# Attention pipeline: probability tiles turned three steps behind their scores in place of two

### Which function is being tuned?

```python
B, H, S, D = 4, 8, 576, 64
scores = q @ k.T / sqrt(D)              # per batch and head, then the causal mask
a = exp(scores - scores.max(-1)); a /= a.sum(-1) + 1e-9
local = a @ v
phi = where(x > 0, x, exp(x) - 1) + 1
mem_out = (phi(q) @ M_prev) / (phi(q) @ z_prev + 1e-6)
attn = g * mem_out + (1 - g) * local    # g = sigmoid(beta), per head
x = attn as (2304, 512) tokens
x = moe(x)                              # one expert of 8 per token, hidden 1024
out = moe2(x)                           # all 8 experts, weights P normalized over rows and columns
```

### What does the change do?

On TensorE, in step `s`, the turn is that of `s - 3` and the output that of `s - 4`, or of `s - 5` for a head's first tile. VectorE's copy of the turned tile, ScalarE's copy of a finished head and the routing in the last batch move a step with them. The turn of finished token tiles (`x_turn`) takes the other PSUM bank. Behind the last step one more turn and two more outputs are left over. No instruction is added or dropped.

```diff
@@ x_turn
-                pe.wait_ge(s_ptc, b * len(steps) + s - 2)
+                pe.wait_ge(s_ptc, b * len(steps) + s - 3)
...
-                    mm_ = t_.transpose(pst[:, (s + 1) % 2, cc * P:(cc + 1) * P], xs[:, t, cc * P:(cc + 1) * P], ident[:])
+                    mm_ = t_.transpose(pst[:, s % 2, cc * P:(cc + 1) * P], xs[:, t, cc * P:(cc + 1) * P], ident[:])
@@ TensorE, body
-                    if last and s == 22:
+                    if last and s == 23:
                         first_ranks()
-                    if last and s == 32:
+                    if last and s == 33:
                         first_sources()
-                    if last and s in (19, 24, 34):
-                        pe.wait_ge(s_ro, (19, 24, 34).index(s) + 1)
+                    if last and s in (20, 25, 35):
+                        pe.wait_ge(s_ro, (20, 25, 35).index(s) + 1)
...
-                    if exists(b, last, s - 2, T):
-                        turn(b * T + s - 2, *steps[s - 2])
-
-                    for back_by in (4, 3):
-                        if (back_by == 4) == (steps[s - back_by][1] == 0) and exists(b, last, s - back_by, T):
+                    if exists(b, last, s - 3, T):
+                        turn(b * T + s - 3, *steps[s - 3])
+
+                    for back_by in (5, 4):
+                        if (back_by == 5) == (steps[s - back_by][1] == 0) and exists(b, last, s - back_by, T):
                             output(b * T + s - back_by, *steps[s - back_by], b * H + (steps[s - back_by][0] if s >= back_by else -1))
...
             batches(body)
+            output(NH * NI - 5, *steps[-5], NH - 1)
+            turn(NH * NI - 3, *steps[-3])
+            output(NH * NI - 4, *steps[-4], NH - 1)
             turn(NH * NI - 2, *steps[-2])
@@ ScalarE, body
-                    if steps[s - 4][1] == NI - 1 and exists(b, last, s - 4, T):
-                        copy_out(b * T + s - 4, (h - 1) % H, b * H + (h - 1 if h else -1))
+                    if steps[s - 5][1] == NI - 1 and exists(b, last, s - 5, T):
+                        copy_out(b * T + s - 5, steps[s - 5][0], b * H + (steps[s - 5][0] if s >= 5 else -1))
@@ ScalarE, x_copy
-                a_.activation(turned_x(b, j), pst[:, (s + 1) % 2], ACT.Copy).then_inc(s_gc, 1)
+                a_.activation(turned_x(b, j), pst[:, s % 2], ACT.Copy).then_inc(s_gc, 1)
@@ VectorE, body
-                    if exists(b, last, s - 2, T):
-                        turned(b * T + s - 2, *steps[s - 2])
+                    if exists(b, last, s - 3, T):
+                        turned(b * T + s - 3, *steps[s - 3])
...
-                        first_group(b, s)
+                        first_group(b, s - 1)
...
-                    if s % 10 in (1, 4) and exists(b, last, h - 2, H):
-                        h_ = h - 2 if s % 10 == 1 else h - 1
+                    if s % 10 in (2, 5) and exists(b, last, h - 2, H):
+                        h_ = h - 2
                         weights(b * H + h_, b * PH + h // 2 - 1, h_ % H)
             batches(body)
+            turned(NH * NI - 3, *steps[-3])
             turned(NH * NI - 2, *steps[-2])
```

### What did one profiled run look like?

How to read it: one execution, slowest core, us unless ns; L and a number is a source line. 1 busy time by engine, 2 the same in 40 slices (tenths; PEclk the granted TensorE clock), 3 DMA queues, 4 the chain that set the end, 5 groups by cost and what they waited for, 6 DMA issues and landing times.

```text
span 2091.8 us, 33809 instructions
## 1 busy us (share of the span) xinstructions
PE 2051.7 (98%) x11708; PEld 1869.5 (89%) x11708; DVE 1466.1 (70%) x2795; ACT 878.2 (42%) x1874; POOL 717.7 (34%) x613
## 2 busy tenths in 40 slices
PE   7999989999999999999999999999999999999997
PEld 7899879999998989988988998998998998899896
DVE  7887799776768776656676666666667665665663
ACT  6666665554543333333343433433334333333341
POOL 3343351112242423423452432442444342343242
PEclk9999999999999999999999999999999999999999
DMA  7534238677341212221231222121222122122120
GB/s 247 186 113 135 98 107 280 218 225 241 122 142 51 81 62 60 81 71 52 80 106 55 72 81 61 61 81 61 61 81 92 60 81 69 53 81 77 57 70 31
DMA packets 115337, 211.31 MB, mean 101 GB/s; under 512 B 20976, under 2 KB 20976, under 8 KB 115184
## 3 DMA queue, kind: packets, MB, share of 16 engines
q1 hardware_dynamic: 108496, 187.68, 28.8%
q0 software_dynamic: 6400, 20.98, 2.8%
q10 hardware_dynamic: 288, 0.66, 0.1%
HBM read 188.29 MB, written 20.97 MB: 100 GB/s over the span
## 4 chain that ended last, share of the span: by engine, by line
PE 91%; DVE 5%; issue 2%; POOL 0%; ACT 0%; DVEq 0%; ACTq 0%; POOLq 0%
PE b_pso L1786 12%; PE b_pso L1788 12%; PE b_pso L1787 12%; PE b_psp L1732 11%; PE b_psp L1735 11%; PE b_psp L1734 11%; PE a_pso L604 3%; PE b_psp L1141 2%; PE b_psp L1143 2%; PE b_psp L1142 2%; PE b_pso L1141 2%; PE b_pso L1143 2%; PE b_pso L1142 2%; PE a_pst L591 1%; DVE a_pt L874 1%
## 5 line engine op out<-in xcount | busy, mean ns | idle before, releaser
L1553 POOL TENSOR_TENSOR b_w2l<-b_w2r,b_w2h 128x512 fp32r<-128x512 f32 x184 | 232.0, 1292 | 879.0 <-ACT b_w2h L1971 879.0
L1732 PE MATMUL b_psp<-b_x,b_ah 128*128 128x384 f32 x1344 | 450.5, 335 | 0.0
L1786 PE MATMUL b_pso<-b_w2h,b_hh 128*128 128x512 f32 x1152 | 449.6, 390 | 0.4 <-DVE b_acc L2414 0.4
L1735 PE MATMUL b_psp<-b_x,b_al 128*128 128x384 f32 x1344 | 449.9, 335 | 0.0
L1734 PE MATMUL b_psp<-b_x,b_ah 128*128 128x384 f32 x1344 | 449.5, 334 | 0.0
L1788 PE MATMUL b_pso<-b_w2h,b_hl 128*128 128x512 f32 x1152 | 449.4, 390 | 0.0
L1787 PE MATMUL b_pso<-b_w2l,b_hh 128*128 128x512 f32 x1152 | 449.1, 390 | 0.0
L2414 DVE SCALAR_TENSOR_TENSOR b_acc<-b_pso,b_prob,b_acc 128x512 f32<-128x512 f32 x252 | 189.0, 750 | 262.5 <-PE b_pso L1788 255.2
L2007 ACT ACTIVATE b_p1u<-b_psp 128x384 f32<-128x384 f32 x96 | 46.4, 484 | 575.0 <-PE b_psp L1735 575.0
L1788 PEld LDWEIGHTS b_pso<-b_w2h,b_hl 128*128 128x128 f32 x1152 | 216.2, 188 | 45.3
L1786 PEld LDWEIGHTS b_pso<-b_w2h,b_hh 128*128 128x128 f32 x1152 | 216.3, 188 | 44.6 <-DVE b_acc L2414 1.2
(11 more groups left out here) (358 smaller groups left out, 3612.7 us busy)
## 6 DMA issues: line engine op xcount, KB each, us to landing
dense_raw<-in_moe_w SPq DMA_DIRECT2D x192, 256.0 KB, 3.7
b_w2r<-in_moe_w SPq DMA_DIRECT2D x192, 256.0 KB, 2.9
weights_raw<-in_moe_w SPq DMA_DIRECT2D x176, 256.0 KB, 4.0
weights_raw<-in_q SPq DMA_DIRECT2D x30, 320.0 KB, 4.5
weights_raw<-in_k SPq DMA_DIRECT2D x32, 288.0 KB, 4.0
y_sorted<-dense_raw SPq DMA_DIRECT2D x11, 512.0 KB, 4.3
y_sorted<-r_y POOLq DMA_DIRECT2D x22, 256.0 KB, 3.9
weights_raw<-in_p SPq DMA_DIRECT2D x16, 320.0 KB, 3.8
```

What stands on the lines that cost most here:

```text
L1553: g_.tensor_tensor(w2l[:, j, :], w2r[:, j, :], w2h[:, j, :].bitcast(F32), ALU.subtract).then_inc(s_wl, 1)
L1732: t_.matmul(bank, ah[:, i, d, col], bh[i][:, d, :], start=(first and d == 0), stop=False, skip_group_check=True)
L1735: m = t_.matmul(bank, al[:, i, d, col], bh[i][:, d, :], start=False, stop=(d == CH - 1), skip_group_check=True)
L1786: t_.matmul(o, hh[:, f, tok], w2h[:, f, :], start=(q == 0), stop=False)
```

### How long did it take before?

| | before |
|---|---|
| median of 3 runs | 2094.17 us (2093.88 to 2094.32) |
| profiled execution, its own time | 2093.54 us |
| its span in the trace | 2091.8 us |
| PE busy | 2051.7 us (98%) |
| DVE busy | 1466.1 us (70%) |
| ACT busy | 878.2 us (42%) |
| granted TensorE clock, mean | 0.998 of full speed |
| chain that ended last | PE 91%, DVE 5%, issue 2% |

### Did it help?

New time over old: 1.0104, so slower.

| | before | after |
|---|---|---|
| median | 2094.05 us (2093.88 to 2094.32, 4 runs) | 2116.88 us (2113.81 to 2118.32, 4 runs) |
| profiled execution, its own time | 2093.54 us | 2113.81 us |
| its span | 2091.8 us | 2112.1 us |
| PE busy | 2051.7 us | 2060.4 us |

The ratio is 1.0104, with a 95% interval of 1.0092 to 1.0116: 22.8 us slower. The same 11708 matmuls now take 2060.4 us of busy time. The loss is in the attention: VectorE's last maximum starts at 296.4 us before and at 315.3 us after, 18.9 of the 20.3 us between the two spans. The attention's last output starts at 301.68 and at 321.69 us, 20.0 us apart, so about 1.1 us more was lost behind the last maximum, in the drain.

What follows compares the result with a forecast made beforehand. The prediction took TensorE and VectorE as both nearly full in the attention, with TensorE idle only for VectorE's copies. It summed 2094.2 + 2.4 to about 2096.5 us, within 2088.5 to 2104.

Steps and rivals of the forecast that it cites:

- No direct gain: Between ScalarE's exponential and the turn: nothing waits there, so the extra step of slack directly removes about 0 us.
- The wait that counts: Attention's output product waiting for VectorE's copy of the turned tile: 8.7 us in 228 us; claimed to keep its slack.
- TensorE's short step: Attention step with a head's widest maximum (753 ns): claimed to lose its output product, VectorE's copy shrinking from 554 to 420 ns.
- VectorE's loaded stretch: VectorE in each pair of heads: two subtractions of 749 ns and two of 958 ns.
- 0.15 us more wait: TensorE in attention: runs against VectorE's copies a little earlier, 0.15 us per pair, 2.4 us over 16 pairs.
- ScalarE waits 58.4 us for VectorE: Attention: ScalarE waits 58.4 us for VectorE's maxima, taken as showing that it is ahead of the turn.
- 0 for the drain: Behind the last step: a turn and two outputs move into the drain, counted as 0 us.
- The faster side: Attention: VectorE's evened-out steps halve the 0.67 us copy wait per pair, gaining 5.4 us, 2088.8 us; faster by over 0.2%: 0.24.

### Why was the prediction wrong?

The main cause of the measured outcome: turns, copies and outputs moved a step later, while other work of VectorE and ScalarE stayed at its step, so the distances between them changed, and TensorE's outputs wait for copies that now come behind this work. Setting VectorE's `k_low` and `q_low`, the subtractions for the next pair of heads, back to their old distance brought the changed kernel from 22.8 us to 9.7 us over the kernel before; a pair of heads late in a batch, at full clock, took 16.2 us before, 17.6 us after the change and 16.6 us with them set back. The same shift of distance made in the kernel before, without the change, cost 9.3 us, of which part was a lower TensorE clock in three pairs; most pairs at full clock took 0.6 to 0.7 us more.

Point by point:

- *No direct gain, since the turn never waits and ScalarE is ahead.* Right. The turns (L591) had 0.0 us of idle time before them up to 256 us after the change as before it, so the third step had no wait to take away there.
- *The wait that counts keeps its slack, because a copy and its output stay one step apart.* This is the step that failed: the weight loads of the outputs waited 32.4 us for VectorE's copies in place of 18.8 us, and 15.9 us with the subtractions set back. The slack is not a number of steps but the work that stands in them. Between two copies VectorE now had a `q_low` (0.82 us), a `weights` and a maximum, and the widest copy behind them, and one output waited 0.68 us there; before, with a `k_low` (0.75 us) and a narrower maximum in their place, it waited 0.42 us. The prediction noted that TensorE's short step now meets VectorE's loaded stretch, but sized it from the widths of the tiles that meet, not from the place of the subtractions against the copies. It also had the output of the step with the widest maximum go to the step before; by the program the two narrow outputs of that step went to the step behind it, and the step before received the widest one.
- *0.15 us more wait for each of 16 pairs of heads, 2.4 us.* Right in direction and about nine times too small: in a pair inside the third batch, 16.2 us became 17.6 us, 1.4 us more, with the same 127 matmuls.
- *Not seen at all: ScalarE.* The copy of a finished head moved from ahead of the exponential of q to behind it, and the next head's first output, which overwrites what is copied, waited 5.4 us in nine places. With that exponential one step earlier in the changed kernel this wait was gone, and the kernel took 2106.55 us, 12.7 us over the kernel before. "ScalarE waits 58.4 us for VectorE" was true on average and no evidence on the one instruction that mattered.
- *Not seen either: TensorE's clock.* In the profiled execution it fell to its lower level twice in the attention, which it did not in the kernel before. The first time cost about 1.7 us: that pair of heads took 19.3 us, and the same pair of the next batch, at full clock, 17.6 us. What the second cost, in the last batch, no run separates.
- *0 for the drain.* Too low: behind VectorE's last maximum about 1.1 us were lost up to the last output, with the two pieces of work set back as without.
- *The faster side, that evened-out steps let the copies keep up.* It did not occur: the outputs waited longer for the copies, not half as long.

What stays open: with both pieces of work set back (the subtractions, and ScalarE's exponential of q) the kernel was still 8.0 us over the kernel before. In its profiled execution, whose span was 6.4 us longer, nine of the 16 pairs took 0.3 to 0.5 us more and four 0.2 to 0.3 us less, the last two together took 2.1 us more, and 1.1 us went in the drain. In the first of the last two pairs the clock fell (mean 0.86), so part of its 1.2 us may be the clock; the other took 0.9 us more at full clock. That the 0.3 to 0.5 us are the price of the tiles that now meet in a step is likely, but was only argued. The two edits do not add up (10.1 and 13.1 us won alone, 14.8 together): with the subtractions alone set back the wait for ScalarE's copy also fell, from 5.4 to 2.9 us, and the clock fell in two pairs after the change and with the subtractions alone set back, but in one pair with the exponential or with both, so part of these sums is the clock.

Two more edits were tried on that kernel (2101.82 us). A copy ahead of the widest maximum won nothing (2103.22 us); scores ahead of the widest output came to 2099.38 us, by intervals that overlap. These edits moved waits from one step to another.

### What carries over to other kernels?

Changing the depth of a software pipeline moves some work and leaves other work where it is; before predicting, write out for each engine what stands between two uses of a buffer, in us, for each step of the period, with the fixed work in it. An extra step of slack helps only where something waits: look first at the idle time ahead of the very instruction that gets it. When two engines wait for each other and are both nearly full (here 15.5 and 14.5 of 16.2 us), some 0.8 us of work in the wrong step costs time every period, and the mean busy share does not show it.

### What was not expected of the hardware?

TensorE's clock fell inside the attention. Windows of the changed kernel (length, PE, PEld, DVE, ACT, POOL busy, granted clock, DMA share, GB/s):

```profile
76.00:80.00 4.00, 2.14 (x14) 1.72 (x13) 3.54 (x12) 2.95 (x9) 0.00 (x0) 0.90 0.83 267
80.00:84.00 4.00, 4.00 (x25) 3.69 (x24) 1.62 (x5) 1.00 (x5) 0.00 (x0) 0.67 0.37 121
...
288.00:292.00 4.00, 1.74 (x11) 1.33 (x11) 3.93 (x10) 0.80 (x4) 2.61 (x3) 0.85 0.01 2
292.00:296.00 4.00, 3.60 (x16) 3.61 (x17) 3.23 (x13) 1.82 (x5) 1.64 (x3) 0.50 0.00 0
296.00:300.00 4.00, 3.73 (x26) 3.49 (x25) 3.89 (x13) 2.32 (x8) 4.00 (x6) 0.79 0.10 27
```

A share of 0.50 is the level of 1.2 GHz, and TensorE had been busy 1.74 of 4 us just before, with no single wait over 1.7 us. It also fell in the stretch from 76 us, with 2.14 of 4 us busy; yet such a stretch does not always do it: the kernel before kept full clock through these.

```profile
268.00:272.00 4.00, 2.16 (x18) 1.78 (x16) 3.78 (x10) 1.12 (x3) 2.74 (x3) 1.00 0.01 2
276.00:280.00 4.00, 2.25 (x18) 1.83 (x17) 3.93 (x13) 2.38 (x6) 4.00 (x7) 1.00 0.00 0
```

So small waits, put together, may cost a second time through the clock. The profiled execution of every variant had such a fall too, in one to three of the 16 pairs, so small differences between the variants are in part the clock's. The Trainium skill ("TensorE: Matmul & The Clock Gate", Part 1) says that an idle TensorE falls back to 1.2 GHz; the trace agrees on the level, with 0.50 granted, but TensorE was not idle here: it had been busy 1.74 of 4 us.

The subtraction `k_low` took 927 ns on average after the change and 749 ns before, and `q_low` 823 ns in place of 958. They traded places in one collision: in the kernel before a `q_low` took 1.23 us at 194.74 us beside GpSimd's multiply and addition, and after the change the 1.14 us `k_low` at 209.43 us ran beside them.

```profile
209.22 0.73 POOL L497 TENSOR_TENSOR a_ctmp<-a_redm,a_wt 128x320 f32<-128x320 f32 x1
...
209.43 1.14 DVE L838 TENSOR_TENSOR a_kl<-weights_raw,a_kh 128x576 fp32r<-128x576 f32 x1
...
210.03 1.27 POOL L501 TENSOR_TENSOR a_xs<-a_ctmp 128x320 f32<-128x320 f32 x1
```

The addition took 1.27 us here and 0.88 us at 203.59 us, where VectorE had nothing of this kind. The Trainium skill ("SBUF — State Buffer", § SBUF: two separate sides) says that a VectorE operation with two inputs in SBUF and a GpSimd operation that reads SBUF take turns on a shared pair of ports; the durations here, 1.14 us against 0.75 and 1.27 us against 0.88, agree with it.
